# Pairs of chunks share their last down-projection tile, and the last chunk's own part gets its own program: nine expert-weight slots and a reordered expert loop

### What is the reference?

```python
scores = scale * np.matmul(q, k.transpose(0, 1, 3, 2))
kth = np.partition(scores, -32, axis=-1)[..., -32:-31]
attn = softmax(np.where(scores >= kth, scores, -1e9))
x = heads_to_rows(np.matmul(attn, v))              # 2304 x 512
# experts: only rows with x @ w_skip > 0; each row goes to its best expert e
y[mask] = gate_w[mask, None] * (np.maximum(xc[mask] @ w1[e], 0.0) @ w2[e])
out[do_compute] = xc + y                           # other rows stay x
# feed-forward
g = x @ w_gate
val = x @ w_val
return (g * (1.0 / (1.0 + np.exp(-g))) * val) @ w_out
```

### What does the change do?

There are two parts. First, the down of a chunk is cut in thirds (4 inner blocks, 12 matmuls) in place of halves (6 blocks, 18 matmuls), and the two 64-row last tiles of a pair of chunks are one tile of 128 rows: chunks 0 and 2 have four tiles, chunks 1 and 3 have five. Second, the fifth pass is no longer the general loop without its attention, but functions of its own on each engine. There the weights of the experts go through nine slots, of which four lie over buffers of the attention; expert j+1's first layer is issued ahead of expert j's second, its results alternate between two PSUM banks, and the downs have another order and other banks. Cut to its core, the diff is:

```diff
-HFC = FC // 2
+THIRDS = 3
+PF = FC // THIRDS
...
-KD = 2 * NT
+PAIR_TILES = 2 * NT - 1
...
+TAIL_RING = RING + 4
...
-DOWN_AT = (2, 3, 4, 5, W_EXP + NE, W_LATE, W_LATE + 1, W_LATE + 2, W_LATE + 3, W_LATE + 4)
-HI_AT = (0, 1) + DOWN_AT[:-2]
+DOWN_AT = ((2, 3, 4, 5, W_EXP + NE, W_LATE, W_LATE, W_LATE + 1, W_LATE + 1, W_LATE + 2, W_LATE + 3, W_LATE + 4),
+           (2, 3, 4, 5, W_EXP + NE, W_EXP + NE, W_LATE, W_LATE, W_LATE + 1, W_LATE + 1, W_LATE + 2, W_LATE + 2, W_LATE + 3, W_LATE + 3, W_LATE + 4))
...
+def down_tiles(m):
+    return NT - 1 + m % 2
+def tile0(m):
+    return m // 2 * PAIR_TILES + m % 2 * (NT - 1)
+def part0(m):
+    return THIRDS * tile0(m)
+def column0(m):
+    return 0 if m % 2 else LAST
+def stores(n):
+    return 16 * (n + n // PAIR_TILES)
+def downs_at(m, w):
+    return [k for k, at in enumerate(DOWN_AT[m % 2]) if at == w]
+def splits_at(m, w):
+    return [k for k, at in enumerate((0, 1) + DOWN_AT[m % 2][:-2]) if at == w]
...
-        rq = sb("rq", [P, QW])
+        with ExitStack() as r:
+            rq = sb("rq", [P, QW], F32, r)
+            ex = [sb(f"ex{i}", [P, KC * P], F32, r) for i in range(2)]
+        more = [sb("more0", [P, HW])]
+        with ExitStack() as r:
+            more.append(sb("more1", [P, HW], F32, r))
...
+            more += [sb(f"more{i}", [P, HW], F32, r) for i in (2, 3)]
...
-        a32 = sb("a32", [P, FC, TOK])
+        a32 = sb("a32", [P, FC, TOK + LAST])
...
-        ah = [sb(f"ah{i}", [P, HFC, P], F32R) for i in range(2)]
-        al = [sb(f"al{i}", [P, HFC, P], F32R) for i in range(2)]
+        ah = [sb(f"ah{i}", [P, PF, P], F32R) for i in range(2)]
+        al = [sb(f"al{i}", [P, PF, P], F32R) for i in range(2)]
...
-        eb = [sb(f"e{i}", [P, HW]) for i in range(RING - 1)] + [e4]
+        eb = [sb(f"e{i}", [P, HW]) for i in range(RING - 1)] + [e4] + more
...
+        TAIL_H = (pA, psTU[:, 0, :])
+        TAIL_O = (psS[:, 0, :], psS[:, 1, :])
...
+        TAIL_ORDER = [(0, 0)] + [u for j in range(NE) for u in ((j + 1, 0), (j, 1)) if u[0] < NE]
+        TAIL_LOADS = [4 * j + 2 * second + r for j, second in TAIL_ORDER for r in range(2)]
...
+            def tail_w(m, i):
+                q, k = sems[m], TAIL_LOADS[i]
+                j, r = k // 4, k % 2
+                if i >= TAIL_RING:
+                    used(q, TAIL_LOADS[i - TAIL_RING])
+                src = first_half(w1e[j], r) if k % 4 < 2 else second_half(w2e[j], r)
+                sp.dma_start(half(i % TAIL_RING), src).then_inc(q["e_w"][i % TAIL_RING], 16)
...
-                n = NT * m + t
-                sp.wait_ge(o_copied, n + 1)
-                sp.dma_start(out[ds(m * TOK + t * P, rows(t)), :], osb[0:rows(t), :]).then_inc(out_st, 16)
+                sp.wait_ge(o_copied, tile0(m) + t + 1)
+                if t < NT - 1:
+                    sp.dma_start(out[ds(m * TOK + t * P, P), :], osb[:, :]).then_inc(out_st, 16)
+                else:
+                    for i in range(2):
+                        sp.dma_start(out[ds((m - i) * TOK + t * P, LAST), :], osb[i * LAST:(i + 1) * LAST, :]).then_inc(out_st, 16)
...
+            def tail():
+                m = CH - 1
+                sp.wait_ge(a_ready, UNITS * m)
+                for i in range(RING):
+                    tail_w(m, i)
+                sp.wait_ge(out_ready, N)
+                for i in range(RING, TAIL_RING):
+                    tail_w(m, i)
+                store(m - 1, 0)
+                sp.wait_ge(scattered, 16 * NT * (m + 1))
+                tokens(m, 0)
+                tokens(m, 1)
+                for i in range(TAIL_RING, 4 * NE):
+                    if i in (TAIL_RING, TAIL_RING + 4):
+                        tokens(m, 2 + (i - TAIL_RING) // 4)
+                    tail_w(m, i)
+                late_experts(m)
+                store(m - 1, 1)
+                store(m - 1, 2)
+                gv(m, 0)
+                gv(m, 1)
+                store(m - 1, 3)
+                for fc in range(2, FC):
+                    gv(m, fc)
+                for t in range(down_tiles(m)):
+                    store(m, t)
+                sp.wait_ge(out_st, stores(tile0(CH)))
...
             def alo(m, k):
-                n, t, s = KD * m + k, k // 2, k % 2
+                n, t, s = part0(m) + k, k // THIRDS, k % THIRDS
+                col = column0(m) + t * P
                 pool.wait_ge(a_hi, n + 1)
-                nc.gpsimd.tensor_tensor(al[s][:, :, 0:rows(t)], a32[:, s * HFC:(s + 1) * HFC, t * P:t * P + rows(t)], ah[s][:, :, 0:rows(t)],
-                                        ALU.subtract).then_inc(a_lo, 1)
+                nc.gpsimd.tensor_tensor(al[n % 2][:, :, :], a32[:, s * PF:(s + 1) * PF, col:col + P], ah[n % 2][:, :, :], ALU.subtract).then_inc(a_lo, 1)
...
+            def tail():
+                m = CH - 1
+                for k in range(5):
+                    alo(m - 1, k)
+                scatter(m, range(NT))
+                for k in range(5, 8):
+                    alo(m - 1, k)
+                gather(m, range(0, 3))
+                alo(m - 1, 8)
+                gather(m, range(3, NT))
+                for k in range(9, THIRDS * down_tiles(m - 1)):
+                    alo(m - 1, k)
+                for k in range(THIRDS * down_tiles(m)):
+                    alo(m, k)
...
             def ahi(m, k):
-                n, t, s = KD * m + k, k // 2, k % 2
+                n, t, s = part0(m) + k, k // THIRDS, k % THIRDS
+                col = column0(m) + t * P
                 if k == 0:
                     act.wait_ge(a_ready, UNITS * (m + 1))
                 wait(act, o_ready, n - 1)
                 wait(act, a_lo, n - 1)
-                nc.scalar.activation(ah[s][:, :, 0:rows(t)], a32[:, s * HFC:(s + 1) * HFC, t * P:t * P + rows(t)], ACT.Copy).then_inc(a_hi, 1)
-
-            def keep_out(m, t, banks=1):
-                n = NT * m + t
-                act.wait_ge(o_ready, 2 * n + 2)
-                wait(act, out_st, n * 16)
-                nc.scalar.activation(osb[0:rows(t), :], (pD, pB)[t % banks][0:rows(t), :], ACT.Copy).then_inc(o_copied, 1)
+                nc.scalar.activation(ah[n % 2][:, :, :], a32[:, s * PF:(s + 1) * PF, col:col + P], ACT.Copy).then_inc(a_hi, 1)
+
+            def keep_out(m, t, banks=(pD,)):
+                n = tile0(m) + t
+                act.wait_ge(o_ready, THIRDS * (n + 1))
+                wait(act, out_st, stores(n))
+                nc.scalar.activation(osb[:, :], banks[t % len(banks)][:, :], ACT.Copy).then_inc(o_copied, 1)
...
+            def tail():
+                m = CH - 1
+                copy_out(N - 1)
+                ahi(m - 1, 0)
+                ahi(m - 1, 1)
+                for t in range(NT):
+                    router_tile(m, t)
+                ahi(m - 1, 2)
+                ahi(m - 1, 3)
+                router_exp(m)
+                ahi(m - 1, 4)
+                keep_out(m - 1, 0, TAIL_O)
+                ahi(m - 1, 5)
+                ahi(m - 1, 6)
+                copy_tokens(m, 0)
+                relu(m, 0)
+                for j in range(NE):
+                    if j % 2 == 0 and j + 2 < NE:
+                        copy_tokens(m, j // 2 + 1)
+                    if j + 1 < NE:
+                        relu(m, j + 1, TAIL_H[(j + 1) % 2])
+                    keep_y(m, j, j // 2, j % 2)
+                late_experts(m)
+                ahi(m - 1, 7)
+                keep_out(m - 1, 1, TAIL_O)
+                ahi(m - 1, 8)
+                ahi(m - 1, 9)
+                keep_out(m - 1, 2, TAIL_O)
+                ahi(m - 1, 10)
+                for t in range(3):
+                    x_hi(m, t)
+                ahi(m - 1, 11)
+                for t in range(3, NT):
+                    x_hi(m, t)
+                keep_out(m - 1, 3, TAIL_O)
+                for u in range(UNITS):
+                    tanh_unit(m, u)
+                ahi(m, 0)
+                ahi(m, 1)
+                for k in range(THIRDS * down_tiles(m)):
+                    if k + 2 < THIRDS * down_tiles(m):
+                        ahi(m, k + 2)
+                    if k % THIRDS == THIRDS - 1:
+                        keep_out(m, k // THIRDS, TAIL_O)
...
-            def hidden(m, j, r, weights, turned, col):
-                q = sems[m]
+            def hidden(m, j, r, weights, turned, col, banks=(pA,)):
+                q, bank = sems[m], banks[j % len(banks)]
                 if r == 0:
                     pe.wait_ge(q["e_Tc"], turned)
-                    wait(pe, q["e_hc"], j)
+                    wait(pe, q["e_hc"], j + 1 - len(banks))
...
-            def down(m, k, part, banks=1):
-                n, t, s = KD * m + k, k // 2, k % 2
-                if part == 0:
+            def down(m, k, fs, banks=(pD,)):
+                n, t, s = part0(m) + k, k // THIRDS, k % THIRDS
+                if 0 in fs:
                     if s == 0:
-                        wait(pe, o_copied, NT * m + t + 1 - banks)
```

(119 more changed lines are left out.)

36 lines of the change are left out of this document (17 added, 19 removed).

### Where does the old version spend its time?

One profiled execution on the slowest core, in us unless ns is written; L12 is line 12 of the kernel. 1 busy time (PEld: TensorE's weight loads), 2 busy tenths in 40 slices (PEclk: granted clock), 3 DMA queues, 4 the chain that ended last, 5 costly groups with the idle time before them and its releaser, 6 DMA issues.

```text
span 1362.1 us, 32397 instructions
## 1 busy us (share of the span) xinstructions
PE 1167.5 (86%) x13132; PEld 1006.6 (74%) x13132; DVE 879.9 (65%) x1845; ACT 557.3 (41%) x1116; POOL 701.4 (51%) x459
## 2 busy tenths in 40 slices
PE   5575667699889998999799988999899987789989
PEld 4464556577679986787589976777699866668986
DVE  8999897977697789777376789766768320012210
ACT  5556564465443354554243355545432211111111
POOL 5988885777563258665453358655732240020012
PEclk9867666699989999999899999999899989989989
DMA  5643426399644452999334452996324359934411
GB/s 160 235 140 121 139 97 245 109 385 389 229 137 143 155 184 83 367 339 323 114 134 145 153 183 79 370 343 236 136 97 152 123 180 386 389 125 157 160 58 35
DMA packets 127199, 263.41 MB, mean 193 GB/s; under 512 B 8823, under 2 KB 25591, under 8 KB 126784
## 3 DMA queue, kind: packets, MB, share of 16 engines
q1 hardware_dynamic: 118240, 245.35, 51.3%
q0 software_dynamic: 3520, 11.52, 2.4%
q10 hardware_dynamic: 5280, 4.33, 1.0%
HBM read 233.27 MB, written 31.07 MB: 194 GB/s over the span
## 4 chain that ended last, share of the span: by engine, by line
PE 65%; POOL 11%; issue 9%; DVE 5%; ACT 4%; DMA 4%; ACTq 1%; POOLq 0%; DVEq 0%; SPq 0%
PE pA L1061 9%; PE pC L1073 8%; PE psTU L982 5%; PE psTU L998 4%; POOL sc L486 3%; PE psS L973 3%; PE pD L1140 3%; PE pD L1141 3%; PE pD L1142 3%; POOL ex L488 3%; DMA e<-in_w 3%; PE pA L1124 2%; PE pB L1124 2%; PE psS L974 2%; PE pA L1126 2%
## 5 line engine op out<-in xcount | busy, mean ns | idle before, releaser
L486 POOL TENSOR_SCALAR sc<-sc,m 128x576 f32<-128x576 f32 x144 | 250.8, 1742 | 224.2 <-DVE m L772 164.0
L772 DVE MAX8 m<-wk 128x8 f32<-128x576 f32 x432 | 310.3, 746 | 0.1
L781 DVE MATCH_REPLACE8 wk<-m,wk 128x576 f32<-128x576 f32 x288 | 213.9, 743 | 0.0
L488 POOL TENSOR_TENSOR ex<-sc,ex 128x576 f32<-128x576 f32 x144 | 205.5, 1427 | 12.0
L982 PE MATMUL psTU<-cs,ex 128*128 128x128 f32 x720 | 132.3, 316 | 73.3 <-POOL ex L488 64.0
L520 POOL TENSOR_TENSOR al<-a,ah 128x768 fp32r<-128x768 f32 (+1 forms) x40 | 67.0, 1676 | 216.4 <-ACT ah L676 216.3
L982 PEld LDWEIGHTS psTU<-cs,ex 128*128 128x128 f32 x720 | 101.0, 162 | 95.3 <-POOL ex L488 76.1
L772 DVE MAX8 m<-sc 128x8 f32<-128x576 f32 x144 | 108.7, 755 | 85.4 <-ACT sc L563 84.8
L563 ACT ACTIVATE sc<-psS 128x576 f32<-128x576 f32 x144 | 93.7, 651 | 155.5 <-POOL ex L488 98.5
L574 ACT ACTIVATE pT<-psTU 128x640 f32<-128x640 f32 x144 | 101.7, 706 | 131.1 <-PE psTU L982 130.3
L998 PE MATMUL psTU<-vb,pT 128*64 128x65 f32 x2560 | 114.1, 242 | 36.0 <-ACT pT L574 32.4
(11 more groups left out here) (148 smaller groups left out, 2435.5 us busy)
## 6 DMA issues: line engine op xcount, KB each, us to landing
e<-in_w SPq DMA_DIRECT2D x132, 1024.0 KB, 9.2
wh<-wh_scratch SPq DMA_DIRECT2D x48, 512.0 KB, 3.6
wl<-wl_scratch SPq DMA_DIRECT2D x48, 512.0 KB, 4.6
rq<-in_qx SPq DMA_DIRECT2D x32, 320.0 KB, 4.6
rk<-in_kx SPq DMA_DIRECT2D x32, 288.0 KB, 4.2
wh_scratch<-wh SPq DMA_DIRECT2D x12, 512.0 KB, 2.7
wl_scratch<-wl SPq DMA_DIRECT2D x12, 512.0 KB, 4.1
vb<-in_vx SPq DMA_DIRECT2D x16, 325.0 KB, 3.8
```

Of the source, the lines that this page charges most:

```text
L486: nc.gpsimd.tensor_scalar(sc[n % SB][:, :], sc[n % SB][:, :], m8[n % SB][:, TOPK - 1:TOPK], None, ALU.is_ge).then_inc(mask_ready, 1)
L488: nc.gpsimd.tensor_tensor(ex[n % 2][:, 0:S], sc[n % SB][:, :], ex[n % 2][:, 0:S], ALU.mult).then_inc(probs_ready, 1)
L772: nc.vector.max(m8[n % SB][:, 8 * r:8 * r + 8], (wk[n % 2] if r else sc[n % SB])[:, :]).then_inc(done, 1)
L781: nc.vector.match_replace(out=wk[n % 2][:, :], in_to_replace=m8[n % SB][:, 8 * r:8 * r + 8], in_values=(wk[n % 2] if r else sc[n % SB])[:, ...
```

### How fast was the old version?

| what | value |
|---|---|
| time, median of 3 runs | 1366.05 us (1364.19 to 1369.32) |
| the profiled execution, own time | 1363.95 us |
| the profiled execution, span | 1362.1 us |
| PE busy | 1167.5 us, 86% |
| DVE busy | 879.9 us, 65% |
| POOL busy | 701.4 us, 51% |
| ACT busy | 557.3 us, 41% |
| DMA | 263.41 MB, mean 193 GB/s |
| mean granted clock of PE | 0.92 |

### What was expected?

It took the tail's experts as bound by the weight DMA and summed 18 (experts) + 6 (stretch behind them) + 4 (chunk 2's windows) + 1 (final downs) = 29 us saved, giving 1337 us, range 1325 to 1350.

### What happened to the run time?

The edit hardly moved the run time (+0.49%).

The change makes the kernel slightly slower: 1375.15 us (median of 20 runs, 1364.43 to 1385.07) against 1369.75 us (1364.19 to 1375.9) for the kernel before on the same chips. The ratio is 1.0049, with a 95% interval of 1.0026 to 1.0072. The forecast was 1337 us.

A forecast was written before the change was run, and what follows sets the result against it.

The forecast's parts named there:

- the attention's windows with 4 us: Chunk 2's windows: shared tile saves 8 us of matmuls, counted as 4 because DVE binds some windows.
- The strongest way to slower: Experts start 20 us later, PE clock falls, two-third windows stall attention: 1375 us; slower by over 0.5% given 0.02.
- the experts 18: Tail's experts: 69.5 us in place of 87.4, bound by weight DMA, giving 18 us.
- the stretch behind them 6: Experts' end to first gate unit: 84 downs for 90, only a short stop; about 25 us for 31.3.
- the last downs 1: Final downs after the gate units: still 180 matmuls, starting 0.9 us sooner; counted as 1 us.
- the start unchanged: Start of the tail's experts stays near 1116: scatter waits for five low parts, route for one down.
- the weight DMA binds the tail's experts: Tail's experts run 87.4 us, while PE needs only 61 us for eight; DMA moves 391 GB/s.
- 69.5 us: Tail's experts: 62 us for halves, some 3.5 for tokens and outputs, 4 at the ends.
- 62 + 3.5: Tail's experts: 23 waiting halves at 2.7 us make 62 us; tokens and expert outputs on the same queues some 3.5.
- The two waits of 0.78 us in each expert: Tail's experts: both PE waits disappear behind the next expert's first layer.
- The shared tile: Tail: 64-row matmuls cost the same 0.23 us as 128-row ones, so 36 fewer save 8 us, counted in part.

### Why was the prediction wrong?

**The main cause: two thirds of a down in one window with only two split buffers.** The forecast credited the attention's windows with 4 us, from 36 matmuls that the shared tile saves. It added up PE's work and did not look at how far ahead the split parts are made. In the first trace the attention ended 29 us later than before (1112.0 against 1083.0 us). A half per window, with two buffers, leaves one window of lead: a part is split while the down before it runs. With two thirds in a window both buffers are in use in that window. So ACT can make the next high part only when PE's down has ended, POOL makes the low part behind ACT, and PE's next down waits for POOL. The attention's own work stands behind these waits on all three engines. In chunk 3, one window behind the experts grew from 5.2 to 13.4 us, and in chunk 2 PE waited 10.3 us for one low part. From window 22 to window 27 the two chunks lost 24 us in the first trace. Both ways of breaking this chain show its size: with the places kept and four split buffers in place of two (and the last weight's low part left out to make room) the kernel took 1362.2 us, and with at most one third in a window 1356.4 us, where the whole change took 1383.1 and the kernel before 1368.7 on that chip. Restoring the lead gives 21 us and spreading the thirds 27, both more than the whole loss. There the kernel gains 6.5 us with the lead alone restored and 12 with the thirds spread, and loses 14 without the lead (5.4 us in the first runs). The 5.4 us that the first trace lost before chunk 2 stay open: no down runs there.

**Not the moved buffers.** The kernel before with only the new downs, and none of the nine slots, took 1386.3 us, and its attention ended at 1111.8 us, as late as the 1112.0 of the changed kernel's first trace.

**The strongest way to slower was half right.** It named windows with two thirds that stall the attention, beside an expert stage that starts 20 us late, and gave both together almost no chance. The first happened by itself. In the traces the experts started 35.9 us after the attention's end, against 33.0.

**The tail: right mechanism, sizes off.** Its terms came to 25 us (the experts 18, the stretch behind them 6, the last downs 1, the start unchanged). It gave 9 us in the first trace (279 to 270.1 us), and 13.6 and 12.5 us in two further traces with the same tail (265.4 and 266.5 us).

- That the weight DMA binds the tail's experts held. In the kernel with at most one third in a window, with five slots in place of nine, the experts took 85.8 us and not 75.3, and the kernel 1367.5 us (0.9986 times before) where nine slots had 0.9907.
- The experts were forecast at 69.5 us, and took 79.9 up to the first down behind them. In the kernel with one third a window the stage is 79.1 us and splits so: 3.7 us until the first slot is free, as the first layer runs at the lower clock (5.9 us, not 3.95); 69.6 us for 23 halves with the tokens and outputs on the same DMA engines, where 62 + 3.5 were counted; 2.0 us for the last half; and 3.8 us that the profile calls issue, where the code has only the test for late experts (that it is this test was not tried). That last term was not counted. In the trace of the kernel before, the down behind the experts follows without a gap.
- The two waits of 0.78 us in each expert did vanish, but a wait for weights took their place, which follows from the stage being bound by the DMA. They were not added to the sum, rightly.
- The start of the experts did not stay at 33.0 us behind the attention. A third of a down ahead of the router held the route back by 4 to 5.5 us. Yet putting the router first, which brought the ranks 5.5 us forward, moved the experts by 0.7 us only: 1.8 us went to the low parts ahead of the scatter, and 2.9 us to the scatter, which then ran beside the nine weight loads, its DMAs taking a median of 5.6 us to land in place of 3.3. In the change's own order the early loads cost nothing at the start: the experts began 34.7 us behind the attention with five slots and 34.6 with nine.
- From the first down behind the experts to the first gate unit 25 us were forecast and 27.9 measured, against 31.3. The last downs gave 1.4 us where 1 was forecast. The shared tile was worth 5 us in the tail, read from the kernel with the new downs and the old tail (274.1 against 279 us).

### What carries over to other kernels?

When work is laid into fixed windows beside a main loop, count the lead in windows, not only the engine time: two pieces in one window need twice the buffers to be prepared as far ahead as one piece was. Where a ring's producer and consumer are on engines that also serve the main loop, a ring that is too short stops the main loop, not only the side work. In a stage bound by DMA, more slots give what they preload, and the better order alone gave nothing here. Small, dependent DMAs land later when they are issued while large loads still run; in the change's own order they came late enough not to meet them.

### What was not expected of the hardware?

An indirect scatter's landing went from a median of 3.3 to 5.6 us when it was issued 3.7 us earlier, into the last of the weight loads (about 390 GB/s), so that the load of the tokens, which waits for it, went out only 0.8 us sooner. With five slots, where no loads ran beside it, the median was 2.3 us.

In the kernel with one third a window PE was granted 0.50 of full speed (1.2 GHz, the lower level) by the end of the 7.9 us in which it waited for the tokens. The first 128 matmuls behind it took 5.9 us, against 3.9 for the same number right after. The fixed order of the new tail makes this idle time, since the next downs stand behind the experts; that they would fill it was not tried.
